# Linear attention ahead of two expert layers: blocks of 64 tokens instead of 128, on quarters of TensorE's array

## The diff under test

Each tile of 128 tokens becomes two blocks of 64. The scores are made inside each block alone, so a group is 16 products of 64x64 by 64 columns instead of 8, and so is every other group. The state is kept as 64x64 for each head, both heads of a pair above each other, and there is a `middle` state between the two blocks of a tile. The products of the second block of a tile into the state and those of the first block of the next tile share one group (`to_state`). On TensorE the order in a turn is now: from the state (first block, second block), the next tile's scores, into the state, the values of this tile. Both sets of scores banks become one. VectorE's operations on the state and on the weighed scores are full-height and one for each block or tile. The tables for the decay are 64 wide.

```diff
--- before
+++ after
-        S_BANK, O_BANK, K_BANK = (0, 4), (2, 6), (3, 7)
+        S_BANK, O_BANK, K_BANK = 0, (2, 6), (4, 5)
...
@@ -854,78 +864,97 @@
         def _(pe):
             mm = nc.tensor.matmul
 
+            def block_part(kb):
+                return slice(kb * D, (kb + 1) * D)
+
             def scores(n):
                 s = n % 4
                 kt = att_part(s, 0).rearrange("p (a j) -> p a j", a=NPAIR)
                 qt = att_part(s, 1).rearrange("p (a j) -> p a j", a=NPAIR)
                 pe.wait_ge(landed[s], n // 4 * 16 + 16)
+                if n:
+                    pe.wait_ge(pt_ready, n)
+                for a in range(NPAIR):
+                    for kb in range(2):
+                        for z in range(2):
+                            last = mm(bank[block_part(kb), S_BANK + z, a * D:(a + 1) * D],
+                                      kt[z * D:(z + 1) * D, a, block_part(kb)], qt[z * D:(z + 1) * D, a, block_part(kb)],
+                                      start=True, stop=True)
+                last.then_inc(scores_ready, 1)
+
+            def from_state(n, qb):
+                if qb:
+                    pe.wait_ge(middle_ready, n + 1)
+                else:
+                    pe.wait_ge(state_ready, n - 1)
+                pe.wait_ge(qs_ready, n + 1)
                 if n >= 2:
-                    pe.wait_ge(pt_ready, 2 * (n - 1))
-                for a in range(NPAIR):
-                    for z in range(2):
-                        last = mm(bank[:, S_BANK[n % 2] + z, a * CH:(a + 1) * CH], kt[z * D:(z + 1) * D, a, :],
-                                  qt[z * D:(z + 1) * D, a, :], start=True, stop=True)
-                last.then_inc(scores_ready, 1)
-
-            def from_state(n):
-                pe.wait_ge(qs_ready, n - 1)
-                pe.wait_ge(state_ready, 2 * (n - 1))
-                pe.wait_ge(xl_ready, n - 1)
+                    pe.wait_ge(xl_ready, n - 1)
+                given = (state, middle)[qb][n % 2]
                 for a in range(NPAIR):
                     for z in range(2):
                         part = slice(z * D, (z + 1) * D)
-                        last = mm(bank[part, O_BANK[n % 2], a * CH:(a + 1) * CH], state[n % 2][:, a, part],
-                                  qs[n % 2][:, a, :], start=(a == 0), stop=False, skip_group_check=True)
-                last.then_inc(inter_done, 1)
+                        last = mm(bank[part, O_BANK[n % 2] + qb, a * D:(a + 1) * D], given[part, a, :],
+                                  qs[n % 2][part, a, block_part(qb)], start=(a == 0), stop=False,
+                                  skip_group_check=True)
+                if qb:
+                    last.then_inc(inter_done, 1)
 
             def to_state(n):
-                v = att_part(n % 4, 3)
-                if n == 0:
-                    pe.wait_ge(first_keys, H)
-                else:
-                    pe.wait_ge(kd_ready, n)
-                pe.wait_ge(kv_landed[n % 4], n // 4 * 16 + 16)
-                if n >= 2:
-                    pe.wait_ge(state_ready, 2 * (n - 1))
+
+                blocks = [(n, 1)] if 0 <= n < LAST_STATE else []
+                if n + 1 < NT:
+                    blocks.append((n + 1, 0))
+                    pe.wait_ge(kv_landed[(n + 1) % 4], (n + 1) // 4 * 16 + 16)
+                    if n < 0:
+                        pe.wait_ge(first_keys, H)
+                    else:
+                        pe.wait_ge(kd_ready, n + 1)
+                        pe.wait_ge(middle_ready, n + 1)
+                if 1 <= n < LAST_STATE:
+                    pe.wait_ge(state_ready, n)
                 for a in range(NPAIR):
                     for z in range(2):
                         h = 2 * a + z
-                        last = mm(bank[z * D:(z + 1) * D, K_BANK[n % 2], a * D:(a + 1) * D], kd[n % 2][:, h, :],
-                                  v[:, h * D:(h + 1) * D], start=True, stop=True)
+                        for m, kb in blocks:
+                            last = mm(bank[z * D:(z + 1) * D, K_BANK[kb], a * D:(a + 1) * D],
+                                      kd[m % 2][block_part(kb), h, :],
+                                      att_part(m % 4, 3)[block_part(kb), h * D:(h + 1) * D], start=True, stop=True)
                 last.then_inc(kv_ready, 1)
 
             def within(n):
                 v = att_part(n % 4, 3)
                 pe.wait_ge(kv_landed[n % 4], n // 4 * 16 + 16)
-                pe.wait_ge(pt_ready, 2 * n + 2)
+                pe.wait_ge(pt_ready, n + 1)
+                pe.wait_ge(inter_done, n + 1)
                 for a in range(NPAIR):
-                    for z in range(2):
-                        h = 2 * a + z
-                        last = mm(bank[z * D:(z + 1) * D, O_BANK[n % 2], a * CH:(a + 1) * CH],
-                                  v[:, h * D:(h + 1) * D], pt[n % 2][z][:, a, :],
-                                  start=(n < 2 and a == 0), stop=True, skip_group_check=True)
+                    for kb in range(2):
+                        for z in range(2):
+                            h = 2 * a + z
+                            last = mm(bank[z * D:(z + 1) * D, O_BANK[n % 2] + kb, a * D:(a + 1) * D],
+                                      v[block_part(kb), h * D:(h + 1) * D], pt[n % 2][block_part(kb), z, a, :],
+                                      start=(n < B and kb == 0 and a == 0), stop=True, skip_group_check=True)
                 last.then_inc(o_ready, 1)
 
             pe.wait_ge(pool_setup, 4)
             def keep_busy(count):
                 for _ in range(count):
-                    mm(bank[:, K_BANK[1], 0:P], ident[:, :], ident[:, :], start=True, stop=True)
+                    mm(bank[:, O_BANK[1], 0:P], ident[:, :], ident[:, :], start=True, stop=True)
 
             keep_busy(WARM)
-            pe.wait_ge(pool_setup, 6)
             scores(0)
             keep_busy(5)
             scores(1)
             keep_busy(1)
-            to_state(0)
+            to_state(-1)
             for n in range(NT):
-                if n >= 2:
-                    from_state(n)
-                if 1 <= n < LAST_STATE:
+                if n >= B:
+                    from_state(n, 0)
+                from_state(n, 1)
+                if 1 <= n < NT - 1:
+                    scores(n + 1)
+                if n + 1 < NT:
                     to_state(n)
-                for m in (n + 1,) if 1 <= n < PAIRED else (n + 1, n + 2) if n >= PAIRED and n % 2 else ():
-                    if m < NT:
-                        scores(m)
                 within(n)
 
             def gate_val(g, f):
...
             def fade(n):
-                act.wait_ge(state_ready, 2 * (n - 1))
+                act.wait_ge(middle_ready, n + 1)
+                if n >= B:
+                    act.wait_ge(state_ready, n - 1)
                 for a in range(NPAIR):
-                    last = nc.scalar.activation(faded[n % 2][:, a, :], state[n % 2][:, a, :], ACT.Copy,
+                    last = nc.scalar.activation(faded[n % 2][:, a, :], middle[n % 2][:, a, :], ACT.Copy,
                                                 scale=powers[:, H + a, P:P + 1])
                 last.then_inc(faded_ready, 1)
 
+            fade(0)
             for n in range(NT):
                 attention_tile(n)
-                if n + 2 < LAST_STATE:
-                    fade(n + 2)
-                if n == NT - 4:
+                if n + 1 < LAST_STATE:
+                    fade(n + 1)
+                if n == NT - 2:
                     for h, ready in enumerate((first_high, gvh_ready)):
                         act.wait_ge(first_halves[h], 16)
                         copy(gvh[0][:, h * GT:(h + 1) * GT], flat(h)).then_inc(ready, 1)
...
             def weigh(n):
                 if n >= 2:
                     dve.wait_ge(o_ready, n - 1)
-                for z in range(2):
-                    if n == 0:
-                        mask(z)
-                        dve.wait_ge(tables_ready, z + 1)
-                    dve.wait_ge(scores_ready, n + 1)
-                    V.tensor_tensor(pt[n % 2][z][:, :, :],
-                                    bank[:, S_BANK[n % 2] + z, :].rearrange("p (a i) -> p a i", a=NPAIR),
-                                    decay[:, z, :, :], ALU.mult).then_inc(pt_ready, 1)
+                dve.wait_ge(scores_ready, n + 1)
+                V.tensor_tensor(pt[n % 2][:, :, :, :],
+                                bank[:, S_BANK:S_BANK + 2, 0:NPAIR * D].rearrange("p z (a i) -> p z a i", a=NPAIR),
+                                decay[:, :, :, :], ALU.mult).then_inc(pt_ready, 1)
 
             def tokens_low(n):
-                cols = token_cols(n)
-                low(xl[:, :, cols], bank[:, O_BANK[n % 2], :].rearrange("p (a i) -> p a i", a=NPAIR), xh[:, :, cols],
-                    xh_ready, n + 1, xl_ready)
-
-            def add_state(n):
```

(158 more changed lines are left out.)

## What the kernel has to compute

```python
block = 64
Dmask = np.where(rel >= 0, lam[:, None, None] ** rel[None, :, :], 0.0)
lam_pow = lam[:, None, None] ** (pos[None, :, None] + 1)
lam_block = lam ** block
for b in range(nb):
    qb, kb, vb = (q[:, :, sl], k[:, :, sl], v[:, :, sl])
    intra = np.einsum('bhic,bhjc->bhij', qb, kb) * Dmask[None]
    intra = np.einsum('bhij,bhjd->bhid', intra, vb)
    inter = np.einsum('bhid,bhde->bhie', qb * lam_pow[None], kv_state)
    out[:, :, sl] = intra + inter
    rev_pow = lam[:, None, None] ** (block - 1 - pos[None, :, None])
    kb_dec = kb * rev_pow[None]
    kv_state = lam_block[None, :, None, None] * kv_state + np.einsum('bhsd,bhse->bhde', kb_dec, vb)
```

## The kernel as it stood

| | before |
|---|---|
| time, median of 3 runs | 525.8 us (525.12 to 528.53) |
| span of the profiled execution | 523.7 us |
| TensorE busy, share of the span | 98% |
| VectorE busy, share of the span | 70% |
| mean granted TensorE clock | 0.997 |
| last group of value products (L904) begins | 45.44 us |
| first products of the gated layer (L946) begin | 46.47 us |

### Profiler output for the unedited kernel

One profiled execution on the slowest core, in us unless ns is written; L12 is line 12 of the kernel. 1 busy time (PEld: TensorE's weight loads), 2 busy tenths in 40 slices (PEclk: granted clock), 3 DMA queues, 4 the chain that ended last, 5 costly groups with the idle time before them and its releaser, 6 DMA issues.

```text
span 523.7 us, 8533 instructions
## 1 busy us (share of the span) xinstructions
PE 513.3 (98%) x3199; PEld 437.5 (84%) x3199; DVE 368.3 (70%) x622; ACT 251.2 (48%) x433; POOL 70.5 (13%) x86
## 2 busy tenths in 40 slices
PE   8999999999999999999999999999999999999995
PEld 7998888888888887887888888678989999999994
DVE  7889998795865647954766676566778687786820
ACT  4754464635453424432424544476455555555511
POOL 5852000000000000010000020044131120301001
PEclk9999999999999999999999999999999999999998
DMA  8995134213130304647254556158998989986011
GB/s 281 393 321 216 38 124 161 97 64 122 40 120 22 105 16 141 221 136 255 81 153 138 205 191 250 67 174 252 325 327 277 286 272 289 273 291 201 0 29 36
DMA packets 37095, 91.58 MB, mean 175 GB/s; under 512 B 7494, under 2 KB 17734, under 8 KB 33470
## 3 DMA queue, kind: packets, MB, share of 16 engines
q1 hardware_dynamic: 28062, 77.61, 44.4%
q0 software_dynamic: 3712, 11.30, 7.4%
q10 hardware_dynamic: 5280, 2.13, 1.6%
HBM read 78.58 MB, written 13.34 MB: 176 GB/s over the span
## 4 chain that ended last, share of the span: by engine, by line
PE 94%; DVE 1%; DMA 1%; ACT 1%; issue 1%; SPq 0%; POOLq 0%; POOL 0%
PE bank L1021 18%; PE bank L946 17%; PE bank L1235 14%; PE bank L954 13%; PE bank L1245 12%; PE bank L978 6%; PE bank L1169 2%; PE bank L904 2%; PE bank L866 2%; PE bank L1150 2%; PE bank L877 2%; DMA stages<-attn_in 1%; PE bank L1276 1%; PE bank L893 1%; ACT x L1321 1%
## 5 line engine op out<-in xcount | busy, mean ns | idle before, releaser
L1709 DVE TENSOR_TENSOR ewl<-stages,ewh 128x1024 fp32r<-128x1024 f32 x50 | 60.7, 1222 | 12.8 <-ACT ewh L1321 12.7
L1245 PE MATMUL bank<-ewh,eh 128*128 128x512 f32 x192 | 59.7, 392 | 1.0 <-DVE eh L2221 1.0
L1321 ACT ACTIVATE ewh<-stages 128x1024 fp32r<-128x1024 f32 x50 | 52.1, 1052 | 0.3 <-DMA stages<-expert_w 0.3
L1654 ACT ACTIVATE eh<-bank 128x240 fp32r<-128x240 f32 x48 | 17.9, 372 | 52.8 <-PE bank L1235 52.5
L708 POOL DMA_DIRECT2D stages<-expert_w x8 | 4.6, 576 | 256.7 <-DVE more_hl L1709 182.8
L1245 PE MATMUL bank<-ewl,eh 128*128 128x512 f32 x96 | 37.9, 395 | 0.0
L1245 PEld LDWEIGHTS bank<-ewh,eh 128*128 128x128 f32 x192 | 32.8, 189 | 5.7 <-DVE eh L2221 1.5
L1235 PEld LDWEIGHTS bank<-exh,ewh 128*128 128x128 f32 x224 | 33.1, 188 | 4.2
L1235 PE MATMUL bank<-exl,ewh 128*128 128x240 f32 x224 | 34.6, 277 | 0.0
L946 PE MATMUL bank<-xh,gvh 128*128 128x512 f32 x128 | 34.4, 391 | 0.0
L946 PE MATMUL bank<-xl,gvh 128*128 128x512 f32 x128 | 34.2, 389 | 0.0
(11 more groups left out here) (296 smaller groups left out, 1193.1 us busy)
## 6 DMA issues: line engine op xcount, KB each, us to landing
stages<-expert_w SPq DMA_DIRECT2D x21, 1024.0 KB, 8.8
stages<-mlp_w SPq DMA_DIRECT2D x23, 768.0 KB, 4.5
stages<-attn_in SPq DMA_DIRECT2D x18, 512.0 KB, 7.2
stage<-expert_w SPq DMA_DIRECT2D x7, 1024.0 KB, 9.8
stages<-expert_w POOLq DMA_DIRECT2D x8, 512.0 KB, 5.7
stages<-mlp_w SPq DMA_DIRECT2D x13, 256.0 KB, 4.0
stage<-attn_in SPq DMA_DIRECT2D x6, 512.0 KB, 7.8
held<-c SPq DMA_DIRECT2D x12, 256.0 KB, 2.0
```

What stands on the lines that cost most here:

```text
L1245: last = mm(bank[:, Y_BANK + t, 0:DM], (ehh, ehl)[z][f % 2][:, t * P:(t + 1) * P], expert_bufs(par)[w][:, f, KD * P:], start=(f == 0 and n ...
L1321: return nc.scalar.activation(dst, src, ACT.Copy)
L1654: nc.scalar.activation(slots(ehh[f % 2]), hidden_psum(f), ACT.Relu).then_inc(ehh_ready, 1)
L1709: V.tensor_tensor(dst, src, high.bitcast(F32), ALU.subtract).then_inc(inc, 1)
```

## Forecast, written ahead of the run

TensorE bounded attention before; afterwards a 3.1 us loop between TensorE and VectorE would, beside 2.8 us of loads. A tile falls from 3.47 to about 3.2 us, eleven give 3 us, partly lost: 523.0 us, range 518.0 to 529.5 us.

## On the chip

New time over old: 1.032, so slower.

The changed kernel takes 542.38 us (median of 4 runs, 541.82 to 544.48) against 525.94 us before (median of 4 runs): the ratio is 1.032, with a 95% interval of 1.0287 to 1.0352. It is 16.4 us slower. The first products of the gated layer begin at 62.82 us instead of 46.47 us, 16.35 us later, so all of the loss lies in the attention stage.

What follows compares the result with a forecast made beforehand.

Steps and rivals of the forecast that it cites:

- TensorE bounded the stage before: Attention stage before the change: waits go from one TensorE group to the next, about 3.47 us a steady tile.
- its groups would shrink on four quarters: TensorE's attention groups: 32 records on four quarters take about 0.5 us; a tile would need 2.4 us of TensorE.
- VectorE's work would fall from 2.8 to 2.2 us a tile: VectorE in attention: two half-height state operations become full-height ones, cutting work from 2.8 to about 2.2 us a tile.
- a loop over scores, weighing, the low part and the products from the state: Attention, between TensorE and VectorE: the new order closes this loop, also adding the first block; 3.1 us with handovers.
- a tile would go from 3.47 to 3.2 us and eleven tiles would give 3 us: Attention stage's total gain: 3 us over eleven tiles, some lost at the start and where the next stage's weights arrive.
- The strongest way to the other side: TensorE's attention groups: quarter records cost 31 ns like halves, 4.0 us a tile, 531.5 us in all; slower by over 1%: 0.14.
- the loads, 1 MB a tile at 374 GB/s: Attention tile loads: they stand beside the loop and take 2.8 us a tile.

## Afterwards

### Why the prediction was wrong

The forecast was 523.0 us, and the kernel took 542.4 us instead of 525.9 us, 16.4 us slower.

The main cause: TensorE ran out of instructions. The change doubles the matmuls, and with their weight loads TensorE's records in the profile (two for a float32 matmul, two for its weight load) go from 128 to 256 a tile. TensorE's instructions come in packets of 16 KB, 256 records each. In the changed kernel TensorE stands still at every 256th record but one, from record 449 to 2753, for 0.5 to 3.65 us, 14.8 us in sum, and goes on 1.2 to 1.6 us after a packet has landed.

Three runs bear this out. With each product twice as wide, so that the records are halved again and the columns, the other engines' work and the loads are kept, the kernel took 527.4 us. With the records put back as products of one column it took 549.2 us and the idle times were there again, 9.0 us of them; part of that loss goes with a low clock and is not separated. With the tiles' loads cut to an eighth, the changed kernel took 536.0 us and kept about 9 us of idle time, so some 6 us of the loss are due to packets that are late beside the loads.

With the loads cut, a packet's whole round, from TensorE's going on at one border of 256 records to its going on behind the next packet, takes about 3.8 us: 1.3 us to the packet's start, 1.05 us to move, 1.45 us until TensorE goes on. A tile of the changed kernel needs one round, and at 3.3 us it would be faster than that. Before, a tile took half a packet and 3.35 us.

The idle times account for nearly all of the 16.4 us. VectorE's first split of attended tokens begins 5.25 us later than before (18.12 instead of 12.87 us), and 3.06 us of that are idle time; the ten turns after it take 11.25 us more (44.79 instead of 33.54 us), with 11.73 us of idle time in them.

The Trainium skill has the block: Runtime: NRT & Kernel Launch, Instruction fetch mechanics, says that the store for instructions is refilled in blocks of 16 KiB, or 256 instructions, and that the next block is fetched while the current one runs, so that the cost is mostly hidden. The traces agree with the size (idle times 256 records apart, packets of 16,384 bytes). The cost was hidden before, where TensorE crossed a border in 6.2 to 7.2 us and no gap there was over 0.12 us; in the changed kernel it is 14.8 us, and there the traces differ from the page.

Point by point:

- That TensorE bounded the stage before, and that its groups would shrink on four quarters: right. The 32 matmul records of a group on four quarters take 0.47 us, where 0.5 us was forecast.
- That VectorE's work would fall from 2.8 to 2.2 us a tile: right.
- That a loop over scores, weighing, the low part and the products from the state would hold a tile at 3.1 us: right in the kernel with half the records, where a turn without an idle time is 3.09 us. In the changed kernel a turn is 3.31 us once the idle times are taken off (44.79 us for ten turns, less 11.73 us; an estimate, since the other engines work on in the idle times).
- That a tile would go from 3.47 to 3.2 us and eleven tiles would give 3 us: this step failed. It counted the array's time, the other engines and the loads, and put the supply of instructions at nothing without a reason: a tile of the changed kernel takes 4.48 us, of which 1.17 us, in the mean of ten, are idle time at a border of 256 records. The gain was also read too high, since 3.47 us was one steady tile and the ten turns before average 3.35 us. With half the records they average 3.19 us, which gives 1.6 us, and VectorE's first split begins 1.9 us later (14.80 instead of 12.87 us), for which no run shows the cause: nothing is left, and that kernel's gated layer starts at 46.30 us, as good as before.
- The strongest way to the other side was given as quarters that cost as much a record as halves, at 531.5 us. The time did come out on that side, but not by the price of a record: it was 15 ns on four quarters.
- That the loads, 1 MB a tile at 374 GB/s, bound a tile at 2.8 us: this was never reached. The loads moved 235 GB/s in the stretch from 20 to 25 us.

The low clock is small in the changed kernel: 3.4 us at 1.2 GHz, beginning in the last 0.14 us of the longest idle time, so 1.7 us at most at half the speed (an estimate). What share of the 16.4 us it holds was not measured apart.

### What to carry to other kernels

Cutting each matmul into quarters doubled the instructions for the same columns here, so count an engine's instructions over a stage beside its busy time: one packet of 256 records took a round of about 3.8 us even with the loads cut to an eighth (3.5 to 4.9 us from one packet's start to the next), or 15 ns a record, a matmul's weight load counted for itself. If a stage falls below that, make each product wider before making it smaller. The run with wide products was a test of this and no kernel to use: it computed the second and fourth pair of heads with the first and third pair's keys, values and states. In a profile, idle time that is put down to "issue", cuts through a group and comes back at a fixed count of records belongs beside the packets of the instruction queue.

### What the runs showed of the hardware

- A packet of instructions moves in 0.9 to 1.4 us in the attention stage of the changed kernel, and TensorE goes on 1.2 to 1.7 us after it has landed. With the tiles' loads at their usual rate the packet started as late as 4.45 us after the idle time before had ended (42.99 to 47.44 us); with the loads cut to an eighth, 2.2 us at most.
- Four 64x64 quarters take 32 float32 matmul records of 64 columns in 0.47 us; two 128x64 halves took 16 in 0.49 us.
- Near the end of an idle time of 3.65 us TensorE's clock fell to 1.2 GHz, for 3.4 us, and near the end of one of 2.78 us, with the loads cut to an eighth, for 3.4 us too; over an idle time of 3.06 us, at 13.75 us in the changed kernel, it did not fall. In the kernel with products of one column the clock was at 1.2 GHz for 27.3 us of the first 63 us.
